# Moving the diagonal's elementwise products from GpSimd to VectorE, and the copy of turned k inside the ScalarE chain

## The diff under test

For chunks 2 to 5, VectorE issues all the products of the diagonal: in chunk c of layer 1, for k = c + 2, in slots 10 (keys), 11 (bonus and the first sum), 12 (second sum, values of half 0), and in slot 3 of the next chunk (values of half 1); for k = 2 in slots 11, 13, 14 and 15 of chunk 0. They stand after the slot's scalar_tensor_tensor. GpSimd keeps chunks 0 and 1. The natural loads of chunk 2 are issued ahead of the first group's. ScalarE copies the turned k between its first and second activation where the slot has no level in `now`, and after the third, as before, elsewhere.

```diff
-SUMS = ((3, 4), (13, 14), (10, 11))
+DIAGONAL_FIRST = {3: [("sums", 1, 0)], 4: [("sums", 1, 1)],
+                  11: [("keys", 2, 0), ("keys", 2, 1)], 13: [("bonus", 2, 0)], 14: [("bonus", 2, 1), ("sums", 2, 0)],
+                  15: [("sums", 2, 1), ("values", 2, 0)]}
+DIAGONAL = {10: [("keys", 0), ("keys", 1)], 11: [("bonus", 0), ("bonus", 1), ("sums", 0)],
+            12: [("sums", 1), ("values", 0)]}
+VALUES_1 = 3
...
+        def diagonal_at(c, f):
+
+            if c == 0:
+                return DIAGONAL_FIRST.get(f, [])
+            now = [("values", c + 1, 1)] if 2 <= c + 1 < NC and f == VALUES_1 else []
+            return now + [(what, c + 2, g) for what, g in DIAGONAL.get(f, []) if c + 2 < NC]
...
+                if c == 0:
+                    load_natural(c + 2)
                 load_group(c + 2, 0)
-                load_natural(c + 2)
+                if c > 0:
+                    load_natural(c + 2)
                 load_group(c + 2, 1)
...
-            for k in range(1, NC):
-                for g in range(2):
-                    times_keys(k, g)
-                for g in range(2):
-                    times_bonus(k, g)
-                for g in range(2):
-                    diagonal_output(k, g)
+            for g in range(2):
+                times_keys(1, g)
+            for g in range(2):
+                times_bonus(1, g)
+            for g in range(2):
+                diagonal_output(1, g)
...
                                      bias=consts[:, 0:1], scale=0.5).then_inc(p_ready, 1)
+                if row is not None and not now:
+                    k_turned_of(c + 1, row)
...
-                if row is not None:
+                if row is not None and now:
                     k_turned_of(c + 1, row)
...
+            def diagonal_part(what, k, g):
+                if what == "keys":
+                    dve.wait_ge(nat_in[g], k * 32 + 32)
+                    nc.vector.tensor_tensor(rows(r_nat, g), rows(r_nat, g), rows(k_nat, g), ALU.mult)\
+                        .then_inc(rk_multiplied[g], 1)
+                if what == "bonus":
+                    dve.wait_ge(rk_multiplied[g], k + 1)
+                    nc.vector.tensor_tensor(rows(r_nat, g), rows(r_nat, g), u_nat[:, None, :].broadcast_to([P, 2, DM]),
+                                            ALU.mult).then_inc(product_ready[g], 1)
+                if what == "sums":
+                    diagonal_sums(k, g)
+                if what == "values":
+                    dve.wait_ge(diagonal_ready[g], k + 1)
+                    dve.wait_ge(v_in[g], k * 16 + 16)
+                    dve.wait_ge(xt_filled, (k - 1) * B + 2 * g + 2)
+                    nc.vector.tensor_tensor(
+                        rows(ynat, g).rearrange("p b (h d) -> p (b h) d", d=D), v_[g].rearrange("p (n d) -> p n d", d=D),
+                        diagonal[:, g * 2 * H:(g + 1) * 2 * H, None].broadcast_to([P, 2 * H, D]),
+                        ALU.mult).then_inc(vd_ready[g], 1)
...
-                for k, slots in [(1, SUMS[0]), (2, SUMS[1])] if c == 0 else [(c + 2, SUMS[2])]:
-                    if k < NC and f in slots:
-                        diagonal_sums(k, slots.index(f))
+                for what, k, g in diagonal_at(c, f):
+                    diagonal_part(what, k, g)
```

More of the change, by code:

```diff
@@ L811, in diagonal_sums, with rows @@
                                         mybir.AxisListType.X, ALU.add).then_inc(diagonal_ready[g], 1)
+            def rows(buf, g):
+                return buf[:, 2 * g:2 * g + 2, :]
+            def diagonal_part(what, k, g):
[17 more added lines that the diff above has]
+                        ALU.mult).then_inc(vd_ready[g], 1)
             def output(k, b):
```

## The program it belongs to

```python
# r, k, v, w: (4, 8, 768, 48) f32; u: (8, 48); x: 3072 tokens of 384; d_ff 2048
for t in range(S):
    cur = einsum('bhd,bhe->bhde', u[None] * kt, vt)
    y[:, :, t] = einsum('bhd,bhde->bhe', rt, state + cur)
    state = wt[..., None] * state + einsum('bhd,bhe->bhde', kt, vt)
x = y as (B * S, H * D)
h = x @ w_in;  g = h if h >= 1, 0 if h <= -1, else (h + 1) ** 2 / 4;  x = g @ w_out
h = x @ w2_in; g = h if h > 0 else exp(h) - 1;                                 out = g @ w2_out
```

## Where the time went without the edit

| | before |
|---|---|
| median of three runs | 1077.66 us |
| profiled execution's own time | 1075.09 us |
| its span | 1073.3 us |
| TensorE matmul busy | 1013.1 us (94%) |
| VectorE busy | 613.2 us (57%) |
| ScalarE busy | 493.7 us (46%) |
| GpSimd busy | 113.1 us (11%) |
| mean granted TensorE clock | 0.992 |

### Profiler output for the unedited kernel

How to read it: one execution, slowest core, us unless ns; L and a number is a source line. 1 busy time by engine, 2 the same in 40 slices (tenths; PEclk the granted TensorE clock), 3 DMA queues, 4 the chain that set the end, 5 groups by cost and what they waited for, 6 DMA issues and landing times.

```text
span 1073.3 us, 23096 instructions
## 1 busy us (share of the span) xinstructions
PE 1013.1 (94%) x10088; PEld 817.7 (76%) x10088; DVE 613.2 (57%) x938; ACT 493.7 (46%) x835; POOL 113.1 (11%) x74
## 2 busy tenths in 40 slices
PE   4377999999999999999999999999999999999998
PEld 4366777777777787878777888888888888888886
DVE  6986867778667776767774354443433334333332
ACT  2223433534353445344444676644444544445443
POOL 6942103003000300120000000000000000000000
PEclk9998999999999999999999999999999999999999
DMA  8405022012202020302020500000000000000000
GB/s 312 122 28 208 2 93 114 33 40 95 75 31 100 35 75 31 134 1 75 31 90 4 204 1 30 30 30 30 4 27 30 30 29 6 25 30 1 31 1 29
DMA packets 24692, 61.70 MB, mean 57 GB/s; under 512 B 2448, under 2 KB 6928, under 8 KB 24592
## 3 DMA queue, kind: packets, MB, share of 16 engines
q1 hardware_dynamic: 24592, 60.24, 15.5%
HBM read 50.79 MB, written 9.44 MB: 56 GB/s over the span
## 4 chain that ended last, share of the span: by engine, by line
PE 86%; DVE 8%; issue 2%; ACT 2%; DMA 2%; POOL 1%; SPq 0%; ACTq 0%; DVEq 0%; POOLq 0%
PE down_bank L420 36%; PE up_bank L420 27%; PE g_bank L420 16%; PE y_bank L420 5%; DVE att L780 2%; DVE att L802 2%; DVE att L794 2%; DVE att L792 1%; DMA att<-kT_dram 1%; PE y_bank L461 1%; DVE g_lo L838 1%; PE y_bank L527 1%; ACT scratch L696 1%; ACT scratch L703 0%; ACT k_nat L624 0%
## 5 line engine op out<-in xcount | busy, mean ns | idle before, releaser
L624 ACT CAST g_hi<-scratch 128x512 fp32r<-128x512 f32 x192 | 119.4, 622 | 265.0 <-PE down_bank L420 140.5
L420 PE MATMUL down_bank<-g_hi,wout_lo 128*128 128x512 f32 x576 | 237.5, 412 | 0.0
L420 PE MATMUL down_bank<-g_hi,wout_hi 128*128 128x512 f32 x576 | 227.8, 395 | 0.0
L420 PE MATMUL down_bank<-g_lo,wout_hi 128*128 128x512 f32 x576 | 227.8, 395 | 0.0
L838 DVE TENSOR_TENSOR g_lo<-scratch,g_hi 128x512 fp32r<-128x512 f32 x192 | 139.8, 728 | 110.0 <-ACT g_hi L624 108.4
L420 PE MATMUL up_bank<-x_hi,win_lo 128*128 128x512 f32 x432 | 174.7, 404 | 2.0 <-DVE x_lo L844 2.0
L420 PE MATMUL up_bank<-x_lo,win_hi 128*128 128x512 f32 x432 | 171.4, 397 | 0.0
L420 PE MATMUL up_bank<-x_hi,win_hi 128*128 128x512 f32 x432 | 171.2, 396 | 0.0
L420 PEld LDWEIGHTS down_bank<-g_hi,wout_lo 128*128 128x128 f32 x576 | 108.9, 189 | 26.0
L420 PEld LDWEIGHTS down_bank<-g_hi,wout_hi 128*128 128x128 f32 x576 | 108.9, 189 | 25.6
L420 PEld LDWEIGHTS down_bank<-g_lo,wout_hi 128*128 128x128 f32 x576 | 109.2, 190 | 21.2
(11 more groups left out here) (80 smaller groups left out, 1161.2 us busy)
## 6 DMA issues: line engine op xcount, KB each, us to landing
att<-rT_dram SPq DMA_DIRECT2D x12, 512.0 KB, 3.6
att<-kT_dram SPq DMA_DIRECT2D x12, 512.0 KB, 4.5
att<-wT_dram SPq DMA_DIRECT2D x12, 512.0 KB, 6.4
r_nat<-rN_dram SPq DMA_DIRECT2D x12, 384.0 KB, 7.0
k_nat<-kN_dram SPq DMA_DIRECT2D x12, 384.0 KB, 8.2
att<-vN_dram SPq DMA_DIRECT2D x12, 384.0 KB, 7.2
x_dram<-r_nat SPq DMA_DIRECT2D x18, 256.0 KB, 2.3
ynat<-x_dram SPq DMA_DIRECT2D x6, 768.0 KB, 4.3
```

The costliest lines, as they stand in the source:

```text
L420: return nc.tensor.matmul(out, lhsT, rhs, start=start, stop=stop, **kw)
L624: return nc.scalar.copy(out, in_)
```

## On the chip

Run time went down by 1.5%.

The kernel after takes 1061.68 us (median of four runs, 1060.35 to 1062.71) against 1077.34 us for the kernel before in the same comparison: ratio 0.9849, 95% interval 0.9826 to 0.9873. Run again on another occasion it took 1062.25 us, ratio 0.9861 (0.9844 to 0.9877). The profiled executions' spans are 1073.3 and 1059.0 us, 14.3 us apart. Two profiles of one kernel can differ by the start of layer 1 alone: a second one of the kernel after has a span of 1061.3 us, 2.3 us more than the first, and all of that lies before slot 2 of chunk 0.

A forecast was written before the change was run, and what follows sets the result against it. The prediction took TensorE to bound the kernel and summed 7.6 + 1.3 + 1.5 - 1.5 = about 9 us saved, hence 1069 us, range 1063.5 to 1074.5; faster by over 0.5% had chance 0.78.

The forecast's parts named there:

- Which engine bounds: Layer 1: TensorE is busy nearly without a gap, so only its idle time or a low clock can be won.
- The idle time of the bursts: TensorE idle in and after GpSimd's four bursts for chunks 2 to 5: 1.4 + 3 x 2.1 = 7.6 us go.
- The copy of the turned k: Releases TensorE late eight times, 5.0 us in all, mostly already counted; copying before two activations saves about 1.3 us new.
- The dips of the clock: Low granted TensorE clock after bursts: one or two dips at about 1.5 us each, half saved, 1.5 us in the sum.
- The price on VectorE: 24 added products near 0.95 us each; those in chunk 0's slots 13 to 15 and in slot 12 may return 1 to 2 us.
- The way to 1080 us: Extra products in slots 12 to 15 delay the next row's turning 2 to 3 us in four chunks, eating the gain.

## Looking back

### Why the prediction was right in kind and short in size

The forecast was 1069 us, faster, range 1063.5 to 1074.5 us; the kernel took 1061.68 us against 1077.34 us, 15.7 us less, where 8 to 9 were forecast.

A few words first. A slot is one of the sixteen tiles into which layer 1 cuts a chunk, a level one stage of the attention's pair products, woven into some slots; VectorE makes each level and TensorE consumes it. A burst is GpSimd's run of four products of the diagonal, about 8.5 us, once for each of chunks 2 to 5. Times of slots are steps between the starts of one and the same activation of ScalarE in two slots that follow each other.

The main cause of the gain is that the bursts held VectorE while TensorE needed the attention levels from it. In chunk 1 a scalar_tensor_tensor of 0.69 us took 2.34 us in a burst, the next two instructions 1.86 and 2.35 us, TensorE then waited 2.07 us for the level, and ran at half clock for 3.4 us after it. With the products alone on VectorE the kernel took 1066.99 us against 1075.88 us, 8.9 us less. The second cause is the copy of the turned k: moved alone between two activations of ScalarE it brought 1071.12 us, 4.8 us less.

The prediction summed 7.6 us for TensorE's idle time in and after the bursts, 1.3 us for the copies, 1.5 us for the clock, less 1.5 us for the work added to VectorE: 8.9 us. Term by term:

- Which engine bounds, right: after the change TensorE has no idle time in layer 1 from 125 us on.
- The idle time of the bursts, right: forecast 1.4 us and three times 2.1 us, measured by the steps from slot to slot 0.90 us in chunk 0 and 2.14 us in each later chunk without the clock. The agreement in chunk 0 is partly luck: the 1.42 us there were one wait for the copy of k, made longer by the burst, of which about 0.5 us belongs to the copy.
- The copy of the turned k, the step that failed. The prediction held that most of its 5.0 us of waits lay inside the stretches already counted for the bursts and added only 1.3 us. In fact only the one wait of 1.42 us did. The other seven, 0.51 or 0.52 us each and 3.6 us together, lie elsewhere: in chunks 1 to 3 the windows of the bursts end in slot 10 or 11, while the copies that TensorE waits for stand in slot 12, the first of them at 271 us when the burst ended at 256 us. The idle time in and behind the burst of chunk 1 that was taken for them (0.80 and 1.26 us in two windows) was one wait for the level, whose 2.07 us run across the edge of the windows. Measured: 0.57 to 0.60 us in each of eight slots, 4.67 us.
- The dips of the clock, the right mechanism and half its size. Of the three 2.1 us waits of the kernel before, two were followed by 3.4 us at a granted clock of 0.50; a slot with such a dip is 1.5 us longer (6.05 or 6.02 us against 4.52), 3.06 us in all, of which 1.5 were counted. In the profile with the early copy alone, which keeps the waits, it is two of three again. None of the twelve profiles without these waits has a dip between 101 and 1055 us.
- The price on VectorE, forecast at 1 to 2 us, was nothing. The size of a product was right (0.91 us, forecast near 0.95), but TensorE does not wait for them even in a slot with a level: with all four products of a chunk in slot 9, a level slot, the kernel took 1061.82 us. A price appears with seven operations, 6.2 us, in one slot: 1064.31 us, 0.77 us a chunk. The way to 1080 us that the prediction named, products that delay the turning of the next row by 2 to 3 us, did not come: slots 12 to 15 of chunks 1 to 3 are as long as before within 0.03 us, or shorter (slot 13, 7.39 instead of 7.98 us).

With the terms set right the sum is 7.32 for the bursts' waits, 3.06 for the clock and 4.67 for the copies, less 0.73 because layer 1 began later in this profile: 14.32 us, the distance of the two spans. Of the 5.4 us that the prediction's sum lacks, the copies are 3.4, the clock 1.6 and the price on VectorE 1.5; the bursts' term and the later start take 1.0 back.

It was neither the engine alone nor the place alone. Four variants have the early copy and differ in the products. Left as they were, the kernel took 1071.12 us. With those of the last three chunks moved behind the last level, but each chunk's still in one run of 8 us on GpSimd, VectorE was held as before (2.28 us for 0.69) and the kernel took 1063.97 us; with all of them spread over the light slots on GpSimd it took 1063.86 us. With VectorE doing them all, those of the last three chunks in the level slot, it took 1061.82 us. So the loss needed both, an engine held for 8 us and levels due in that time. What GpSimd still lacks in these two variants lies in one slot of chunk 0, where the early copy waits for its products (9.32 and 10.37 us instead of 7.39); on VectorE the products of that slot end in time.

That the two engines exclude each other is read from durations; no experiment here shows what it is that they share. The Trainium skill, "SBUF — State Buffer", section "Who interferes with whom", says that VectorE and GpSimd share one pair of ports under an exclusive lock, and its section "SBUF: two separate sides" adds that an instruction of VectorE with two inputs in SBUF takes part when the GpSimd operation reads SBUF, and that whoever starts first keeps the pair for the whole instruction. The trace agrees as far as it goes: even the 128x32 product took 1.86 us in the burst against 0.23 us, about one GpSimd product (2.0 to 2.1 us), while the two COPY_PREDICATED that read PSUM took 1.34 us in it and 1.32 to 1.37 us elsewhere. The Trainium skill, "GPSIMD Engine Reference", section "Engine selection", puts elementwise work with two inputs on VectorE, with GpSimd about twice as slow; here a product takes 0.9 us on VectorE, and on GpSimd 1.8 us around the first slot and mostly 2.0 to 2.1 us in the bursts.

### What to carry to other kernels

Before counting what a slow side engine costs, look at what the other engine's instructions take while it runs, and at who waits for them: a run of GpSimd products is harmless in stretches with slack and expensive where a chain passes through VectorE. Moving such work to VectorE can even lower its busy time (613.2 to 611.5 us with 24 instructions more). And when two kinds of waits are added up, place each in time before calling them the same: a total of a view of waits has no position.

A copy that releases the bounding engine belongs ahead of work that nobody waits for yet; but each early wait put into an in-order engine passes on the lateness of what it waits for. In chunk 0 ScalarE's copy in slot 12 waited 2.33 us for GpSimd's products when these were spread, and the step to slot 13 took 9.32 us instead of 7.39.

### What the runs showed of the hardware that was not expected

In the kernel after the granted clock was at half for 51 us of the start-up (17 to 68 us), which lowers its mean to 0.969 from 0.992, yet layer 1 began only 0.73 us later than before. A second profile of it, with a mean of 0.991 and no such stretch, began layer 1 at 89.56 us instead of 88.53 and reached the second slot at 98.67 us instead of 96.25. So TensorE's clock did not decide how long the start-up of these two took. Nor does the mean clock of a run tell its time: the kernel after took 1061.1 and 1062.26 us at 0.969, 1060.35 and 1062.71 us at 0.991, and with the early copy alone in the kernel before the four runs at 0.966 to 0.968 took 1070.61 to 1071.25 us, the two at 0.985 and 0.988 1072.64 and 1073.63 us. Where a dip lies decides what it costs: 3.4 us at half clock in layer 1 made a slot 1.5 us longer.

A fraction of a microsecond decided whether an instruction of VectorE was held. In two profiles with the same code for chunk 0, a scalar_tensor_tensor that started 0.12 us after GpSimd's product took 2.28 us, and one that started 0.24 us before it took 0.69 us.
